# Attention, dense MoE layer and routed experts in one kernel: attention probabilities of 15 tiles transposed by DMA, SyncE's queue in another order, VectorE scales the first gathered rows

### What does this kernel compute?

```python
# q, k, v: (4, 8, 576, 64); chunks of 64 rows
scores = scale * q_c @ k_c^T
attn = exp(scores - max) / (sum + 1e-09)
x = (attn @ v_c) as 2304 tokens x 512
h = x @ w_in                       # 512 x 2048
x = (h * clip(h + 3, 0, 6) / 6) @ w_out
noisy = x @ w_gate + log1p(exp(x @ w_noise)) * noise   # 8 experts, best two per token
w = softmax of the two
out[token] = sum over its two experts of w * (relu(x @ w1[e]) @ w2[e])   # 512 -> 1024 -> 512
```

### What does the change do?

For tiles 3 to 17 TensorE's four transposes of the probabilities and ScalarE's copy out of PSUM are gone. VectorE writes the probabilities as two planes of 16-bit halves (`halve_probs`), SyncE turns them with one two-byte DMA transpose (`turn_probs`), and VectorE puts the halves together (`merge_pT`), at step `at_f + 2`. SyncE's queue is reordered: dense weight pieces 9 to 15 are loaded after the first such transpose, and the zeroing of the spare rows comes after the last. At the end the scaling of the 18 `y_lo` tiles moves from GpSimd, where it stood between the two series of gathers, to VectorE.

```diff
--- before.py
+++ after.py
@@ -88,8 +88,12 @@
 
         at[0] = ATT_AT
         QKVs = [place(f"QKV{r}", [P, QKV], F32) for r in range(RING)]
+        PROBS_AT = at[0]
         probs = place("probs", [P, 8, CH], F32)
+        EX_AT = at[0]
         ex = [place(f"ex{r}", [P, 8, CH], F32) for r in range(2)]
+        p_halves = [place(f"p_halves{r}", [P, 2 * DM], U16, EX_AT + r * DM * 4) for r in range(2)]
+        pT_halves = place("pT_halves", [P, 2 * KD, P], U16, PROBS_AT)
         pT = place("pT", [P, KD, P], F32)
         mx = place("mx", [P, 8], F32)
         rs = place("rs", [P, 8], F32)
@@ -208,6 +212,8 @@
         softmax_step = sem("softmax_step")
         probs_ready = sem("probs_ready")
         probsT_in_psum = sem("probsT_in_psum")
+        probs_halved = sem("probs_halved")
+        probs_turned = sem("probs_turned")
         pT_ready = sem("pT_ready")
         av_ready = sem("av_ready")
         xh_ready = sem("xh_ready")
@@ -347,19 +353,30 @@
                 load_piece(f)
             sp.wait_ge(av_ready, 2)
             sp.dma_start(QKVs[1][:, :], qkv[TB]).then_inc(qkv_loaded[1], 16)
-            for f in range(6, NF):
+            for f in range(6, 9):
                 load_piece(f)
             sp.wait_ge(zero_ready, 1)
             blank = zero_tile[:].unsqueeze(1)
+
+            def turn_probs(t):
+
+                sp.wait_ge(probs_halved, t - TB + 1)
+                sp.dma_start_transpose(out=pT_halves[:], in_=p_halves[(t - TB + 1) % RING][:]).then_inc(probs_turned, 16)
+
+            for t in range(TB + 1, T):
+                sp.wait_ge(av_ready, t - 1)
+                sp.dma_start(QKVs[t % RING][:, :], qkv[t]).then_inc(qkv_loaded[t % RING], 16)
+                turn_probs(t - 1)
+                if t == TB + 1:
+                    for f in range(9, NF):
+                        load_piece(f)
+                g = (t - TB - 1) * CLEAR
+                sp.dma_start(ys[g * P:(g + CLEAR) * P, :].rearrange("(n p) m -> p n m", p=P),
+                             blank.to_broadcast([P, CLEAR, DM])).then_inc(ys_cleared, 16)
+            turn_probs(T - 1)
             sp.dma_start(xs[E * CAP:E * CAP + SPARE * P, :].rearrange("(n p) m -> p n m", p=P),
                          blank.to_broadcast([P, SPARE, DM])).then_inc(spare_stored, 16)
             sp.dma_start(ys[(G - 1) * P:G * P, :], zero_tile[:, :]).then_inc(ys_cleared, 16)
-            for t in range(TB + 1, T):
-                sp.wait_ge(av_ready, t - 1)
-                sp.dma_start(QKVs[t % RING][:, :], qkv[t]).then_inc(qkv_loaded[t % RING], 16)
-                g = (t - TB - 1) * CLEAR
-                sp.dma_start(ys[g * P:(g + CLEAR) * P, :].rearrange("(n p) m -> p n m", p=P),
-                             blank.to_broadcast([P, CLEAR, DM])).then_inc(ys_cleared, 16)
 
             w1v = w1.rearrange("e (n p) f -> e p n f", p=P)
             w2v = w2.rearrange("e (n p) f -> e p n f", p=P)
@@ -537,12 +554,6 @@
                 if t >= ABREAST:
                     pool.wait_ge(lo_got[t % ABREAST], 16 * (t // ABREAST))
                 gather(t, 0, y_lo[t][:, :], lo_got[t % ABREAST])
-            pool.wait_ge(wmix_ready, 2)
-            for r in range(ABREAST):
-                pool.wait_ge(lo_got[r], 16 * T // ABREAST)
-            for t in range(T):
-                nc.gpsimd.tensor_scalar(y_lo[t][:], y_lo[t][:], wmix[:, t, 0:1], None, ALU.mult).then_inc(lo_scaled, 1)
-
             done = pool.value_load(done_tab[0:1, E - 1:E], min_val=1, max_val=G)
             pool.wait_ge(y_stored, done * 16)
             pool.sem_inc(wait_carrier, 1)
@@ -645,8 +656,6 @@
                             t = 3 * i + 3 + s
                             if f == at_f:
                                 exponentials(t, ring_of(par, s))
-                            if f == at_f + 2:
-                                take_pT(t, 7)
                             if f == at_f + 3:
                                 x_high(t, 1 - par, s, 5)
                     if gate and f == RATIO_AT[not attend]:
@@ -771,6 +780,8 @@
             def shift_scores(t, r, bank, first=False):
                 if not first:
                     dve.wait_ge(shifted, t)
+                if not isinstance(t, int) or t - 2 >= TB:
+                    dve.wait_ge(probs_turned, 16 * (t - 2 - TB + 1))
                 dve.wait_ge(scores_ready, t + 1)
                 sc = pair_view(bank, 0, 256).rearrange("p z (n k) -> p z n k", k=CH)
                 nc.vector.tensor_reduce(mx[:].rearrange("p (z n) -> p z n", z=2), sc, AX_X, ALU.max).then_inc(max_known, 1)
@@ -789,9 +800,23 @@
                 dve.wait_ge(softmax_step, 3 * t + 2)
                 nc.vector.reciprocal(rinv[:], rs2[:]).then_inc(softmax_step, 1)
                 dve.wait_ge(softmax_step, 3 * t + 3)
-                if not first:
+                if not isinstance(t, int) or t > TB:
+                    dve.wait_ge(pT_ready, t)
+                elif not first:
                     dve.wait_ge(probsT_in_psum, t)
                 nc.vector.tensor_tensor(probs[:], ex[r][:], rinv[:].unsqueeze(2).to_broadcast(wide8), ALU.mult).then_inc(probs_ready, 1)
+
+            def halve_probs(t, r):
+                dve.wait_ge(probs_ready, t + 1)
+                nc.vector.tensor_copy(p_halves[r][:].rearrange("p (w c) -> p w c", w=2),
+                                      probs[:].rearrange("p g k -> p (g k)").bitcast(U16).rearrange("p (c w) -> p w c", w=2)
+                                      ).then_inc(probs_halved, 1)
+
+            def merge_pT(t):
+                dve.wait_ge(probs_turned, 16 * (t - TB + 1))
+                dve.wait_ge(av_ready, t)
+                nc.vector.tensor_copy(pT[:].rearrange("p n c -> p (n c)").bitcast(U16).rearrange("p (x w) -> p w x", w=2),
+                                      pT_halves[:].rearrange("p (w n) c -> p w (n c)", w=2)).then_inc(pT_ready, 1)
 
             def x_low(t, par, s, bank):
                 dve.wait_ge(xh_ready, t + 1)
@@ -961,6 +986,9 @@
                                 shift_scores(t, r, 5)
                             if f == at_f + 1:
                                 normalise(t, r)
+                                halve_probs(t, r)
+                            if f == at_f + 2:
+                                merge_pT(t)
                             if f == at_f + 3:
                                 x_low(t, 1 - par, s, 5)
                     if not attend and f == 1:
@@ -1148,6 +1176,11 @@
             take_y(GL - 1)
 
 
+            dve.wait_ge(wmix_ready, 2)
+            for r in range(ABREAST):
+                dve.wait_ge(lo_got[r], 16 * T // ABREAST)
+            for t in range(T):
+                nc.vector.tensor_scalar(y_lo[t][:], y_lo[t][:], wmix[:, t, 0:1], None, ALU.mult).then_inc(lo_scaled, 1)
             for t in range(T):
                 dve.wait_ge(lo_scaled, t + 1)
                 dve.wait_ge(hi_got[t], 16)
@@ -1385,9 +1418,6 @@
                                 pe.wait_ge(qkv_loaded[r], 16 * ring_uses(w3, base, s))
                                 pe.wait_ge(xl_ready, t)
                                 scores(t, QKVs[r], 5)
-                            if f == at_f + 2:
-                                pe.wait_ge(pT_ready, t)
-                                transpose_probs(t, 7)
                             if f == at_f + 3:
                                 if gate and s == 0:
                                     pe.wait_ge(gate_step, GATE_STEPS * (i - 1) + 1)
```

### What did one profiled run look like?

One profiled execution on the slowest core, in us unless ns is written; L12 is line 12 of the kernel. 1 busy time (PEld: TensorE's weight loads), 2 busy tenths in 40 slices (PEclk: granted clock), 3 DMA queues, 4 the chain that ended last, 5 costly groups with the idle time before them and its releaser, 6 DMA issues.

```text
span 1020.1 us, 18598 instructions
## 1 busy us (share of the span) xinstructions
PE 985.9 (97%) x5883; PEld 834.0 (82%) x5884; DVE 439.2 (43%) x830; ACT 340.9 (33%) x483; POOL 504.7 (49%) x761
## 2 busy tenths in 40 slices
PE   6999999999999999999999999999999999999993
PEld 6888988988988988988878878778787878888882
DVE  5453355344345345464555443334343344343114
ACT  2333333332343343332423333333333333333331
POOL 5994001101100200597563867848485785914694
PEclk9999999999999999999999999999999999999997
DMA  8822032132132120624365665646566564338429
GB/s 325 320 89 63 21 105 87 44 119 85 42 84 103 63 63 2 226 84 164 123 227 137 167 173 134 174 123 175 164 172 167 142 167 129 87 92 204 128 76 336
DMA packets 119836, 137.39 MB, mean 135 GB/s; under 512 B 80352, under 2 KB 80480, under 8 KB 119776
## 3 DMA queue, kind: packets, MB, share of 16 engines
q1 hardware_dynamic: 95536, 70.79, 24.2%
q0 software_dynamic: 12288, 44.05, 13.7%
q10 hardware_dynamic: 11952, 21.76, 7.0%
HBM read 77.07 MB, written 40.63 MB: 115 GB/s over the span
## 4 chain that ended last, share of the span: by engine, by line
PE 61%; POOL 25%; DMA 6%; issue 4%; DVE 2%; POOLq 1%; ACT 1%; ACTq 0%; DVEq 0%; SPq 0%
PE ps L1232 20%; PE ps L1246 13%; POOL W L490 11%; PE ps L1219 8%; POOL W L486 8%; PE ps L1351 7%; PE ps L1250 6%; DMA y_lo<-routed_y,y_rows 4%; POOL y_lo L544 3%; POOL y_hi L527 2%; PE ps L1268 1%; PE ps L1188 1%; POOL EXraw L473 1%; PE ps L1167 1%; POOLq L465 1%
## 5 line engine op out<-in xcount | busy, mean ns | idle before, releaser
L1219 PE MATMUL ps<-W,xg_part 128*128 (+1 forms) x1032 | 249.2, 396 | 5.0 <-POOLq L497 4.2
L1351 PE MATMUL ps<-W,hT_part 128*128 (+1 forms) x1032 | 251.1, 398 | 1.2 <-ACT hT_part L740 1.2
L1219 PEld LDWEIGHTS ps<-W,xg_part 128*128 128x128 f32 x1032 | 192.6, 187 | 53.6 <-issue 7.4
L1232 PE MATMUL ps<-x_part,W 128*128 128x384 f32 x1152 | 224.9, 344 | 2.7 <-issue 2.1
L1351 PEld LDWEIGHTS ps<-W,hT_part 128*128 128x128 f32 x1032 | 191.2, 189 | 43.4 <-issue 1.7
L1232 PEld LDWEIGHTS ps<-x_part,W 128*128 128x128 f32 x1152 | 200.9, 189 | 7.9 <-issue 3.2
L449 POOL DMA_INDIRECT routed_x<-x,slot_blk x36 | 36.5, 1014 | 320.5 <-DVE slot_blk L883 224.9
L490 POOL TENSOR_TENSOR W<-EXraw,W 128x256 fp32r<-128x256 f32 x224 | 165.0, 770 | 4.7
L1246 PE MATMUL ps<-W,g_part 128*128 128x512 f32 x576 | 149.9, 395 | 0.0
L486 POOL TENSOR_SCALAR W<-EXraw 128x256 fp32r<-128x256 f32 x224 | 106.5, 504 | 80.4 <-PE ps L1351 72.7
L1246 PEld LDWEIGHTS ps<-W,g_part 128*128 128x128 f32 x576 | 106.9, 188 | 17.7
(11 more groups left out here) (183 smaller groups left out, 811.6 us busy)
## 6 DMA issues: line engine op xcount, KB each, us to landing
EXraw<-in_w POOLq DMA_DIRECT2D x24, 1024.0 KB, 6.0
QKV<-qkv SPq DMA_DIRECT2D x15, 768.0 KB, 5.4
routed_y<-y_sb ACTq DMA_DIRECT2D x43, 256.0 KB, 3.9
routed_y<-zero_tile SPq DMA_DIRECT2D x14, 768.0 KB, 7.3
xg<-routed_x ACTq DMA_DIRECT2D x40, 256.0 KB, 2.9
Wraw<-w_moe SPq DMA_DIRECT2D x16, 512.0 KB, 8.9
EXraw<-in_w SPq DMA_DIRECT2D x8, 1024.0 KB, 7.5
out<-y_lo SPq DMA_DIRECT2D x18, 256.0 KB, 4.8
```

Source lines behind the costliest of these rows:

```text
L1219: last = nc.tensor.matmul(dst, a(ha), b(hb), start=(i == 0), stop=(i == n - 1))
L1232: last = nc.tensor.matmul(ps[:, f % 2, 0:TOK], W[hw][:, f * PIECE + n * P:f * PIECE + (n + 1) * P], x_part[par][hx][:, n, :], start=(n == ...
L1351: last = nc.tensor.matmul(ps[:, 4, :], hT_part[hh][:, n, :], W[hw][:, weights(slot, W1W + n * DM, DM)], start=(n == 0 and k == 0), stop=(n ...
```

### What were the times without the change?

| | before |
|---|---|
| median of 3 runs | 1021.15 us (1019.12 to 1026.11) |
| the profiled execution's own time | 1021.77 us |
| its span in the profile | 1020.1 us |
| PE busy | 985.9 us (97%) |
| DVE busy | 439.2 us (43%) |
| ACT busy | 340.9 us (33%) |
| POOL busy | 504.7 us (49%) |
| DMA, mean of the span | 135 GB/s |
| TensorE's granted clock | 0.993 of full |
| L1122, DVE copy hT<-hT_halves, 128x1024 uint16, mean of one | 785 ns |
| L1114, DVE copy h_halves<-ps, 128x1024 uint16, mean of one | 1224 ns |
| routed_y<-y_sb, median from issue to landing | 3.9 us |

### What happened to the run time?

Change in run time: -1.4%.

| | before | after |
|---|---|---|
| median | 1020.35 us (4 runs) | 1007.96 us (4 runs, 1007.29 to 1009.84) |
| ratio to before | | 0.986, 95% interval 0.9829 to 0.9891 |
| the profiled execution's own time, its span | 1021.77, 1020.1 us | 1007.72, 1005.9 us |
| PE, DVE, ACT, POOL busy | 985.9, 439.2, 340.9, 504.7 us | 978.1, 466.1, 331.6, 481.8 us |
| end of the dense part (last copy of a dense result out of PSUM begins) | 486.0 us | 479.1 us |

The 14.2 us between the two spans come from two places: the stream of TensorE ends 5.6 us earlier, and the stretch behind it is 8.6 us shorter.

What follows compares the result with a forecast made beforehand. TensorE was taken to bound the six dense blocks and GpSimd the end, with y_hi gathers behind its y_lo scaling. From 1021 us, less 8 for transposes and 10 for the tail, it forecast about 1003.5 us, range 998 to 1013.

Steps and rivals of the forecast that it cites:

- the tail: End of the kernel: GpSimd's 27.8 us of scaling go, y_hi gathers start earlier, the end comes about 10 us sooner.
- the forecast 8: Dense blocks: 15 tiles without TensorE's transposes make about 9 us, of which 8 are counted.
- the forecast 12 us: Tail: y_hi gathers wait for the store issued at 971.46, landing near 974, and so start 12 us earlier than 986.5.
- The prediction's floor: Tail: TensorE's padding tiles set the end; the last store, issued at 1006.98, lands near 1010 against 1020.
- VectorE is idle from 971 and its 18 multiplications fit in beside the gathers: Tail: VectorE has free time from 971 us for the 18 y_lo scalings while GpSimd gathers y_hi.
- The transposes: Dense blocks: a tile's four transposes take 0.60 us of TensorE, about 9 us over 15 tiles.
- Block 0: First dense block: GpSimd's splitting may partly hold it, so 8 of about 9 us are counted.
- The path of the transposes: Dense tiles: halving 0.8 to 1.2, transfer 3.7, merge 0.8 us; ready 319.3 to 319.6, needed 320.1.
- The rival: Dense tiles: late transfers make VectorE wait in merge_pT, each of 15 tiles costs TensorE 2 us; about 1035 us; slower 0.05.

### Why was the prediction right on the direction and size, and where its terms were off?

The forecast was 1003.5 us, as 1021 less 8 us for TensorE's transposes of the probabilities and less 10 us for the tail; 1007.96 us were measured, 12.4 us under the kernel before, inside the range of 998 to 1013. **The main cause of the gain is the tail: GpSimd no longer spends 27.8 us scaling the y_lo tiles ahead of the y_hi gathers.** With this part alone the kernel gained 0.9% (ratio 0.9911, 0.9885 to 0.9937, about 9 us), and in the profiles the stretch from the last store of routed_y to the end fell from 13.1 to 4.5 us, 8.6 of the 14.2 us between them. The other 5.6 us are TensorE's stream. They look like the forecast 8, but this is luck: the removed transposes brought 5.0 us and block 0 took 2.6 back, and a gain of 3.5 us that nobody had forecast filled the gap. Without it the kernel would have come to about 1011.5 us, still inside the range.

- *The tail, forecast 10 us: the mechanism held, 8.6 us came.* The prediction took the y_hi gathers to wait for the last store with real results, and picked the one issued at 971.46 out of the rows; the profile after shows GpSimd waiting 20 us for just that store (now at 965.86), and the gathers start at 968.90 in place of 986.53, which is the forecast 12 us beyond the 5.6 of the stream. The prediction's floor, the last padding tile's store, is not quite reached: the first gather took 4.87 us in place of 0.95, because VectorE's 18 scalings ran beside it. With the scalings moved 9 us earlier, where GpSimd had no work, it took 0.94 us, VectorE finished 2.9 us sooner, and the span ended 2.45 us behind the last store, so there the floor held. "VectorE is idle from 971 and its 18 multiplications fit in beside the gathers" is the step that was wrong: they fit in VectorE's time and not in GpSimd's. The Trainium skill, "GPSIMD Engine Reference", section "Key points", says that GpSimd shares its SBUF interfaces with VectorE and that they contend when VectorE's instruction runs in a 2-port mode or has two inputs in SBUF. That they contend, the runs show, with 4.87 us against 0.94, though no view names the mode in which the scalings ran; for the second case they show little, since gathers beside VectorE's additions of two SBUF tiles took 0.95 to 1.5 us.
- *The transposes, forecast 0.60 us a tile: 0.43 us came.* The term was the busy time of four pipelined matmuls, which is more than the time by which they hold up the next ones. Blocks 1 and 4, with three tiles each, shrank from 77.6 to 76.3 us. Read as starts of the weight piece's matmuls, a step with transposes had taken 4.55 us and takes 4.19 now, and the step behind it 5.02 and 4.91. So blocks 1 to 4 gave 12 times 0.43, about 5.2 us.
- *Block 0, for whose three tiles 1 us was taken off the saving: it was up to 3.9.* It grew from 77.0 to 79.6 us instead of shrinking by 1.3. One microsecond of this is no cost of the change: the prologue had ended 1.0 us earlier, and a block that GpSimd paces does not end earlier for it. In two other kernels that have the transposes by DMA, where the prologue ended at 20.2 and 20.5 us as before, TensorE waited only 1.5 and 1.6 us for GpSimd, and block 0 took 77.9 and 78.0 us. What is left is an end of block 0 at 98.1 to 98.95 us in place of 97.3. GpSimd splits the dense weights there at almost the pace at which TensorE uses them; its 135 operations up to 95 us took 76.2 us before and 79.1 after, and TensorE waited 3.1 us for them, which it had not done in the kernel before. VectorE's new copies of 16-bit halves are the cause: with both of them on ScalarE, all else unchanged, GpSimd's operations took 76.2 us, block 0 76.7 us, and the kernel ran at a ratio of 0.9821 (0.9798 to 0.9845) to before, against 0.986 (0.9829 to 0.9891) for the change, measured at another time, so that the difference of the two ratios is no measure. The late loading of weight pieces is not the cause: it was still there.
- *A gain that was not forecast, 3.5 us in blocks 2 and 3.* At the turn of the loop over pairs of blocks TensorE had stood still 2.15 us in the kernel before, and its granted clock then averaged 0.66 over 5 us. This stall came some 2 us behind 1.5 MB of loads and zeroing that kept the DMA busy at 0.81. With the zeroing alone issued later in the kernel before, the stall was gone and the two blocks took 155.8 in place of 159.3 us. But with the zeroing put back early in the changed kernel it stayed at 0.7 us, so something that comes with the removed transposes is part of it too. That the loop's new instructions come late behind those transfers is a likely reading; it was only argued, not shown.
- *The path of the transposes, forecast to fit with half a microsecond: it fit with 1.6 us.* The transfers landed in 3.0 to 3.1 us, all 15 of them, against 3.7 at the median for those of the hidden rows in the experts' part. The halving took 0.69 us in blocks 1 to 4, where 0.8 to 1.2 had been counted. The rival, 2 us lost in each tile behind late transfers, did not come about: in no tile did TensorE wait for the path.

The sum of the profiles: 1.0 us (prologue) - 2.6 (block 0) + 5.0 (the other blocks, without the loop's turn) + 3.5 (the loop's turn) - 1.3 (the experts' part) + 8.6 (tail) = 14.2 us. The 1.3 us of the experts' part and the prologue's 1.0 have no shown cause; the experts' part took between 521 and 527 us in the profiles of these kernels, none of which changes its program before the tail, and in four of the eight its last 24 matmuls took 7.2 to 7.4 us at a lower clock in place of 5.8 to 5.9. The two halves of the change, run alone, are worth about 9 us each by their ratios, with intervals of plus or minus 2.6 us, so by whole times neither is clearly the larger; it is the profiles that put the tail ahead. The sum of the halves is over the 14 us of the whole, but the kernel before took 1024.38 us when they were measured, and two kernels close to the changed one (with the 16-bit copies on ScalarE, and with the scaling moved earlier) gained 18 us against the same 1024.38.

### What carries over to other kernels?

Before work is moved from a slow engine to an idle one, look at what runs beside it in its new place: VectorE's copies and scalings between SBUF tiles lengthened GpSimd's operations, and where GpSimd paces a stage, the next engine waits for it. Here ScalarE, or a place in VectorE's program where GpSimd is idle, took the same work without that. And the price of an operation in a full pipeline is the distance between its neighbours' starts with and without it, not its busy time: 0.43 us here in place of 0.60.

### What did the runs show of the hardware?

- Eighteen scalings of 128x512 float32 from SBUF to SBUF took VectorE 7.2 us (0.40 us each), against 27.8 us (1.55 each) on GpSimd. While they ran, the first gather's issue on GpSimd took 4.4 to 5.0 us in four kernels, against 0.94 to 1.01 in the four where no scaling of VectorE ran beside it.
- A 16-bit copy of 128x1024 from SBUF took VectorE 0.69 to 0.76 us in blocks 1 to 4, where GpSimd had little to do. In block 0, beside the splitting, three of the six copies took 1.00 to 1.12 us, and four subtractions of GpSimd 3.66 to 3.71 us where a copy ran beside them, against 2.83 to 3.14 elsewhere in the block. The delay goes both ways.
- A two-byte transfer that turns 128x1024 values landed in 3.0 to 3.1 us in all 15 tiles.
- The same last store of 256 KB landed in 2.0 us on quiet queues, in 3.5 and 5.3 us beside the output's stores (the changed kernel and the one before).
